# Attention preparing steps: the scores between the high and the low half of the value mix

## The diff under test

`mix` is given the halves that it is to issue. In steps 0 and 1 the high half (five matmuls) is issued first, then the wait for `prep_lo` and the scores of head 0, then the low half (five matmuls). The signal `mixed` comes with the low half, as before. The other steps and the last pair are as they were, and so is the first pair, which mixes nothing in its two preparing steps.

```diff
-            def mix(n, par, grp, e, first=False, final=False):
+            def mix(n, par, grp, e, first=False, final=False, halves=range(2)):
                 c0, c1 = GROUPS[grp]
-                if grp == 0 and e == 0:
-                    pe.wait_ge(v_lo, (n + 1) * 3)
-                if not (first and e == 0) and not final:
-                    pe.wait_ge(o_ev, n * 4 + grp * 2 + e)
-                for i, (pt, px) in enumerate(((pth, pxh), (ptl, pxl))):
+                if 0 in halves:
+                    if grp == 0 and e == 0:
+                        pe.wait_ge(v_lo, (n + 1) * 3)
+                    if not (first and e == 0) and not final:
+                        pe.wait_ge(o_ev, n * 4 + grp * 2 + e)
+                for i in halves:
+                    pt, px = ((pth, pxh), (ptl, pxl))[i]
                     for kt in range(QT):
                         ...
-                last.then_inc(mixed, 1)
+                if 1 in halves:
+                    last.then_inc(mixed, 1)
 ...
                     if qt in MIX and not (first and qt < 2):
                         dn, grp, e = MIX[qt]
-                        mix(n + dn, par if dn == 0 else 1 - par, grp, e, first)
+                        apart = qt in PREP and not last
+                        mix(n + dn, par if dn == 0 else 1 - par, grp, e, first, halves=range(1) if apart else range(2))
                     if qt in PREP and not last:
                         pe.wait_ge(prep_lo, (n + 1) * 4 + PREP[qt][0] + 1)
                         scores(*later(n, par, qt, 3), 0)
+                        if qt in MIX and not (first and qt < 2):
+                            dn, grp, e = MIX[qt]
+                            mix(n + dn, 1 - par if dn else par, grp, e, first, halves=range(1, 2))
```

## What the kernel has to compute

```python
B, H, S, D = q.shape                       # 4, 8, 576, 64
scores = scale * np.matmul(q, k.transpose(0, 1, 3, 2))
...
scores = scores + bias.transpose(2, 0, 1)[None, :, :, :]
scores = scores - np.max(scores, axis=-1, keepdims=True)
attn = np.exp(scores)
attn = attn / (np.sum(attn, axis=-1, keepdims=True) + 1e-09)
return np.matmul(attn, v)
...
h = (x @ w1) * (x @ w2) @ w3 @ w_out        # bilinear layer
ye = np.maximum(x @ w1[e], 0.0) @ w2[e]     # expert e, on its tokens
```

## Baseline

| | before |
|---|---|
| median of 3 runs | 1127.16 us (1125.01 to 1129.98) |
| profiled execution, its own time | 1124.27 us |
| its span | 1122.5 us |
| PE busy | 1008.7 us (90%), 6057 matmuls |
| DVE busy | 581.9 us (52%) |
| ACT busy | 556.3 us (50%) |
| POOL busy | 328.3 us (29%) |
| from 170 to 450 us, inside the attention: PE busy | 260.58 us of 280.00 |
| the same: DVE, ACT, POOL busy | 252.40, 240.37, 157.10 us |
| the same: granted TensorE clock | 1.00 |

### One profiled run, no edit

One profiled execution on the slowest core, in us unless ns is written; L12 is line 12 of the kernel. 1 busy time (PEld: TensorE's weight loads), 2 busy tenths in 40 slices (PEclk: granted clock), 3 DMA queues, 4 the chain that ended last, 5 costly groups with the idle time before them and its releaser, 6 DMA issues. The chain is left out here.

```text
span 1122.5 us, 20172 instructions
## 1 busy us (share of the span) xinstructions
PE 1008.7 (90%) x6057; PEld 860.0 (77%) x6058; DVE 581.9 (52%) x1292; ACT 556.3 (50%) x1159; POOL 328.3 (29%) x377
## 2 busy tenths in 40 slices
PE   3888479999999999989999999999928999999996
PEld 1564368887787887889999998989826787888875
DVE  7666389899899989864121212121186322531123
ACT  5666278888888888842211121212134533542233
POOL 4000055555556555521111111102041222221221
PEclk8999799999999999999999999999959999999998
DMA  5543442452452452130000000004008331641111
GB/s 195 153 153 116 160 96 65 118 126 63 109 133 62 102 141 55 46 96 29 20 13 16 19 9 19 9 27 150 29 10 328 109 129 36 214 163 37 47 34 28
DMA packets 137444, 97.13 MB, mean 87 GB/s; under 512 B 103548, under 2 KB 111868, under 8 KB 137406
## 3 DMA queue, kind: packets, MB, share of 16 engines
q1 hardware_dynamic: 133886, 85.91, 25.7%
q0 software_dynamic: 3520, 10.75, 2.9%
HBM read 76.30 MB, written 21.12 MB: 87 GB/s over the span
## 5 line engine op out<-in xcount | busy, mean ns | idle before, releaser
L493 POOL TENSOR_TENSOR prob<-t,rinv 128x576 f32<-128x576 f32 x144 | 162.5, 1147 | 150.2 <-DVE rinv L630 142.0
L838 POOL TENSOR_TENSOR hlo<-prod,hhi 128x384 fp32r<-128x384 f32 x48 | 49.0, 1021 | 255.6 <-ACT hhi L857 255.6
L524 ACT ACTIVATE t<-t,tmin 128x576 f32<-128x576 f32 x144 | 111.2, 772 | 4.7 <-DVE tmin L601 2.2
L601 DVE CUSTOM_DVE_ANT_0 t<-psS,bias_t 128x576 f32<-128x576 f32 x144 | 107.6, 748 | 7.9 <-issue 3.3
L896 DVE TENSOR_TENSOR prod<-left,psS 128x384 f32<-128x384 f32 x48 | 26.6, 554 | 157.2 <-PE psS L949 157.2
L1309 DVE TENSOR_TENSOR htl<-psT,hth 128x512 fp32r<-128x512 f32 x42 | 29.0, 691 | 145.7 <-ACT hth L1187 145.7
L694 PE MATMUL psS<-k2h,q 128*128 128x288 f32 x320 | 94.1, 313 | 11.5 <-DVE tmin L601 8.2
L531 ACT ACTIVATE pth<-psT 128x512 fp32r<-128x512 f32 (+1 forms) x160 | 85.1, 553 | 22.6 <-PE psT L710 20.4
L612 DVE TENSOR_TENSOR ptl<-psT,pth 128x512 fp32r<-128x512 f32 (+1 forms) x160 | 95.4, 630 | 1.0 <-ACT pth L531 0.3
L710 PE MATMUL psT<-ident,prob 128*128 128x128 f32 (+1 forms) x640 | 82.2, 268 | 11.0 <-POOL prob L493 8.5
L694 PE MATMUL psS<-k2l,q 128*128 128x288 f32 x320 | 88.2, 295 | 0.0
(11 more groups left out here) (209 smaller groups left out, 2189.1 us busy)
## 6 DMA issues: line engine op xcount, KB each, us to landing
xT<-in_moe_w SPq DMA_DIRECT2D x56, 512.0 KB, 5.9
bias_scratch<-bias_t SPq DMA_DIRECT2D x12, 886.5 KB, 4.6
qraw<-in_q SPq DMA_DIRECT2D x64, 128.0 KB, 2.4
kraw<-in_k SPq DMA_DIRECT2D x64, 128.0 KB, 2.4
bias_t<-bias_scratch SPq DMA_DIRECT2D x16, 288.0 KB, 3.2
x_scratch<-x SPq DMA_DIRECT2D x18, 256.0 KB, 2.0
vraw<-in_v SPq DMA_DIRECT2D x32, 128.0 KB, 2.2
bias_t<-bias_scratch SPq DMA_DIRECT2D x16, 256.0 KB, 3.8
```

Of the source, the lines that this page charges most:

```text
L493: pool.tensor_tensor(prob[:, w, to, :], t[:, w, e, :], rinv[:, w, e:e + 1].broadcast_to([P, S]), ALU.mult).then_inc(normed, 2 // units(qt))
L524: act.activation(t[:, w, e, :], t[:, w, e, :], ACT.Exp, bias=tmin[:, w, e:e + 1], scale=-1.0, accum_out=rsum[:, w, e:e + 1]).then_inc(expe ...
L601: dve.tensor_tensor_reduce(out=t[:, w, e, :].rearrange("p (a j) -> p a j", a=2), in0=psS[:, e, :].rearrange("p (a j) -> p a j", a=2)[:, :, ...
L838: pool.tensor_tensor(hlo[:, f, :], prod[:, f % 2, :], hhi[:, f, :].bitcast(F32), ALU.subtract).then_inc(h_lo, 1)
```

## Forecast, written ahead of the run

It took a loop through the mix's end, ScalarE's second exp, VectorE's sums and tmin to bind nearly full TensorE's preparing steps. 2.3 us for each of 14 pairs, 32 us, taken as 30, gave 1157 us, range 1142 to 1168.

## On the chip

The edit cost 3.0% of the run time.

| | before | after |
|---|---|---|
| median | 1127.09 us (1125.01 to 1129.98, 4 runs) | 1161.62 us (1158.67 to 1162.97, 4 runs) |
| ratio after to before | | 1.0301, 95% interval 1.0271 to 1.0331 |
| span of the profiled execution | 1122.5 us | 1159.8 us |
| first to last score matmul of the attention | 139.1 to 474.8 us | 138.6 to 512.8 us |
| one pair of heads, start to start | 21.44 us | 23.99 us |

What follows compares the result with a forecast made beforehand.

Steps and rivals of the forecast that it cites:

- slack ahead of the chain: Attention, preparing steps: ScalarE already waits 0.26 us for the mix, TensorE 0.47 us for tmin, so nothing takes up a delay.
- The delay of step 0: Step 0 of a pair: mix ends about 0.9 us later, from four score matmuls (0.53 us) and about 0.35 us idle TensorE.
- The delay of step 1: Step 1 of a pair: eight score matmuls, 1.05 us, and the wait for the query; mix ends about 1.4 us later.
- The two shares: Both preparing steps: score matmuls ahead of the mix's end, 0.53 and 1.05 us; query wait and restart, about 0.35 us each.
- What might be won back: Where TensorE otherwise waits for normalized probabilities: a few tenths a step may return, so 30 us taken instead of 32.
- the 32 of its sum: Preparing steps: 2.3 us later mix end for each of the 14 pairs that mix there, 32 us in all.
- The other side: Second exp does not bind, earlier scores start VectorE's bias additions sooner: 14 us less, 1113 us; faster by over 0.5%: 0.06.
- the loop: Each preparing step: mix end, ScalarE's copy and second exp, VectorE's sums and bias addition, tmin, TensorE again; every link waits.

## Review

### Why the prediction was right

**The main cause.** Standing the scores in the middle of the mix made the mix end later, and in the kernel before the mix end already bound: ScalarE takes its work in program order, and its second exp, which VectorE's sums, its bias addition and so `tmin` wait for, stands behind its copy out of `psO`. The kernel took 1161.62 us instead of 1127.09, a ratio of 1.0301 (1.0271 to 1.0331), and one pair of heads 23.99 us instead of 21.44. Of the 2.55 us a pair, 1.66 stayed when the scores came after eight of the ten matmuls, where TensorE no longer waited for the query; the other 0.89 us are that wait and the restart behind it. With ScalarE's and VectorE's work on the mix put behind the exp and the bias addition, the same change cost 16.3 us instead of 34.5, and most of that was again TensorE's wait for the query. Both of these orders were changed at once: in step 0 VectorE adds up the mix ahead of its sums and depends on the same copy, and that ended 0.14 us before the exp's row sums were there at the example of the kernel after, so the share of the exp by itself is not shown.

**Was there slack ahead of the chain? No.** The prediction held that ScalarE waited 0.26 us for the mix and TensorE 0.47 us for `tmin`, so that nothing would take up a delay. In the kernel after the two became 1.26 us and 0.94 us at the same places. The mix was ready 1.0 us later counted from its first matmul, and TensorE's next turning started 0.94 us later counted from there (5.19 us instead of 4.25). TensorE's own wait for `tmin` grew by 0.47 us alone, because the other half of that delay lies ahead of it, in the wait for the query and the slower restart.

The Trainium skill, in "TensorE: Matmul & The Clock Gate", the table at its beginning, says that ScalarE, VectorE and GpSimd take their queue strictly in order, while TensorE has a partial reorder window for loading weights. The trace agrees for ScalarE: at a step 0 of the kernel after VectorE had written the `tmin` of the second exp by 194.85 us, but ScalarE sat idle for 1.26 us until it could do the copy at 198.53, and began that exp only at 198.86.

**The delay of step 0.** Predicted: about 0.9 us, of which 0.53 us four score matmuls and 0.35 us the wait for the query and the restart. With the scores moved in step 0 alone a pair took 1.01 us longer.

**The delay of step 1.** Predicted: about 1.4 us, eight score matmuls and the same wait. With the scores moved in step 1 alone it was 1.54 us. Together 2.55 us where 2.3 us had been forecast.

**The two shares.** With the scores after eight matmuls, when the query is ready, a pair took 1.66 us longer. The scores' own time ahead of the mix end is therefore 1.66 us of the loss, forecast as 1.58, and the wait for the query 0.89 us, forecast as 0.7. The wait was the term that was sized a little low, by a reading of its rows: the prediction took the high half as over at about 257.15 us, while its row has the low half begin at 257.01, and the query was ready at 257.32. From 257.01 the idle time is 0.14 us longer, about 0.49 us a step instead of 0.35, and 0.44 us was measured.

**What might be won back. Nothing was.** The prediction took 30 us instead of the 32 of its sum, for a few tenths that TensorE might regain where it waits for the normalized probabilities. Fourteen pairs times 2.55 us are 35.7 us, and 34.5 us were measured. Of the 5.7 us between 30 and 35.7, 2 are this discount and most of the rest is the wait for the query, sized low. In the profiled execution one pair of the kernel after took 25.04 us instead of 23.99, at a mean granted clock of 0.93; the prediction had no term for that.

**The other side.** It held that sooner scores would free VectorE. With the scores of head 1 made sooner in the kernel before, nothing changed (ratio 0.9984, 0.9961 to 1.0007; 21.44 us a pair either way). The change itself made the scores of head 0 sooner, and in the timeline after the last of their matmuls ended at 197.76 us, while VectorE read them at 200.03. VectorE's bias addition comes after sums that wait for the exp, so sooner scores only wait longer.

**What the loop was worth.** The prediction put TensorE's two waits for `tmin`, about 0.5 us each, at 14 us for the case that they go. Breaking the chain alone did not bring them: putting the copy out behind the exp, and VectorE's adding up behind its bias addition, in the kernel before brought no time (0.9995, 0.9974 to 1.0015), because the scores of head 1, made behind the turn, became the next thing that VectorE and then TensorE waited for. With these scores made ahead of the turn as well, the kernel took 1122.87 us against 1131.34, a ratio of 0.9934 (0.9911 to 0.9958), and 20.81 us a pair: faster than either kernel of the study, by some 8 us instead of 14.

### What to carry to other kernels

When work is moved ahead of the end of a group, price the group's later end, not only the idle time that the move makes or fills: look who waits for the end, and what stands behind that wait in the waiter's program order. Here ScalarE already waited a few tenths of a microsecond at that place, and a delay of 1.0 us was passed on as 0.94; summed over the 14 pairs that gave the loss within 3 us. If a row shows such a wait at every round, the sum is worth making. Where a chain is broken, look in the new trace for the wait that took its place before giving up on the edit: here the gain came only with a second edit.

### What the runs showed that was not expected

With the scores ahead of the whole mix TensorE's granted clock fell from time to time: pairs of 25.4 to 25.5 us had a granted clock of 1.00 and pairs of 27.0 us one of 0.94 or 0.96, that is, part of them at the lower of the two levels. TensorE was busy 20.15 us of 25.50 in a pair at full clock. The kernel after had one such pair from 170 to 450 us, at 238.50 us busy of 280.00 (the stretch, its length, TensorE's busy us and instructions, granted clock, DMA share, GB/s):

```profile
410.88:435.92 25.04, 21.56 (x147) 0.93 0.61 165
```

In the kernel before, at 260.58 us busy of 280.00, the clock stayed at 1.00 over that stretch. So the added idle time went with a second loss: with the scores ahead of the whole mix 65.4 us were lost where 14 times 4.07 us are 57. That the idle time is what brought the clock down is a reading of these traces; no run tested it by itself.
